# Fourteen of the 27 low-part subtractions of the first weights on GpSimd instead of VectorE

## The chip, the cores and the metric

The kernel runs on one core of one Trainium2 chip. The metric is the device time of one execution in microseconds (us). The profile was taken of one execution by the hardware profiler. The engines go by these names: PE is TensorE, DVE is VectorE, ACT is ScalarE, POOL is GpSimd, SP is the engine that issues nearly all DMAs.

## What is computed

Three layers follow one another. The first is a linear attention with a state that decays at every step:

```
for t in range(768):                      # batch 4, 8 heads, head size 48
    cur   = u[h] * k[t] (outer) v[t]
    y[t]  = r[t] @ (state + cur)
    state = w[t] * state + k[t] (outer) v[t]
```

Its result, laid out as 3072 tokens by 384, is the input of `(sigmoid(x @ w_gate) * (x @ w_val)) @ w_out` with 1536 hidden columns, and that of `relu(x @ w_in)**2 @ w_out` with 2048. All arrays are float32.

## The kernel before

The time axis is cut into six chunks of 128 steps (index c), and the eight heads into four pairs (index g). One chunk of one pair is a unit, numbered n = 4c + g. The attention of a unit is written as sums over blocks, with five levels of pairs of blocks (functions `set_aside` on ACT, line 967, `next_level` on DVE, line 1314, `pair_levels` on PE). PE then leaves the products of neighbouring blocks in PSUM, ACT copies the far ones to the tile `att` (`take_far`, line 1017), and DVE copies the near ones: `near_weights_early` (line 1368) in the first chunk, three predicated copies of 128 partitions, and `near_weights` (line 1344) later, eight predicated copies and four plain ones of few partitions. Each of these copies reads PSUM; a predicated one also reads a mask in SBUF. All count on the semaphore `near.sem`, twelve to a unit (in the first chunk four for each copy).

The products of the two later layers are made in three passes of float32r (`three`, line 792): every float32 operand is split in a high part, which ACT casts, and a low part, which is the operand less its high part:

```
def split_lo(lo, src, hi, ready):
    return tt(lo, src, hi.bitcast(F32), SUB).then_inc(ready, 1)
```

The weights of the second layer are loaded in nine pieces of 128 x 1536 (for each quarter group q of hidden columns: gate, value, output). Each piece is split in thirds, so there are 27 splits of 128 x 512, numbered i. ACT casts the high part (`split_weights`, line 1118, semaphore `whi_ready`), DVE subtracts (`weights_lo`, line 1502, semaphore `wlo_ready`). Both tensors that DVE reads there lie in SBUF.

Where the splits stand in the order of work: in the first chunk only the attention runs. At the end of the units n = 1, 2, 3 DVE makes the low parts 3n-3 to 3n-1, and ACT makes the high ones after its `take_keys`. Then DVE makes the low parts of the first x tile (`split_tile`), whose source is in PSUM. From the second chunk on, the attention of chunk c is interleaved with the second layer of chunk c-1, in 36 slots (nine for each unit). PE takes a gate product, a value product and an output product in turn (`up`, line 797, `down`, line 812), and puts the pair levels of a unit in its slot 5 and the last product of the attention in its slot 8. In the second chunk each of the slots 5 to 22 also has one split, i = slot + 4, on ACT and on DVE (`split_in_chunk`, line 379). ACT does it ahead of the attention's share of the slot, DVE behind it. PE waits for all low parts of a piece before it first uses it; the pieces are first used at the slots 0, 1, 5, 12, 13, 17, 24, 25 and 29.

The waits are written out by hand, and each engine works through its list in order. SP loads the pieces 0 to 2 at the start and two more after each unit of the first chunk. POOL makes constants in the first 10 us (memsets and selects, line 581 on) and does nothing after.

Of the kernel before, what the change touches and what calls it, by code (L numbers as in the profile page):

```python
# [22 lines left out]
F32 = mybir.dt.float32  # L23
F32R = mybir.dt.float32r
I32 = mybir.dt.int32
ALU = mybir.AluOpType
# [18 lines left out]
def at_least(eng, sem, value):  # L45

    if isinstance(value, int) and value <= 0:
        return
    eng.wait_ge(sem, value)


def build_program(nc, r, k, v, w, u, moe_w_gate, moe_w_val, moe_w_out, moe2_w_in, moe2_w_out, out):
# [22 lines left out]
    PARTS = 3  # L75
# [11 lines left out]
    with ctx:  # L87
# [147 lines left out]
        def sem(name):  # L235
            return ctx.enter_context(nc.semaphore(name))
# [39 lines left out]
        w_in = [sem(f"w_in{i}") for i in range(PARTS * NQ)]  # L276
        whi_ready = sem("whi_ready")
        wlo_ready = sem("wlo_ready")

        gate_done = sem("gate_done")  # L280
        val_done = sem("val_done")
# [90 lines left out]
        def third_of(i):  # L372

            if i < FIRST_SPLITS:
                return thirds_of_piece(pieces1[i // THIRDS], i % THIRDS)
            i -= FIRST_SPLITS
            return thirds_of_piece(pieces2[i // THIRDS], i % THIRDS)

        def split_in_chunk(slot):

            i = PARTS * THIRDS + slot - FIRST_SPLIT_SLOT
            return i if PARTS * THIRDS <= i < FIRST_SPLITS else None

        def splits_at_end(f, part):

# [4 lines left out]
            return []  # L390

        FIRST_SPLIT_SLOT = 5
        X3_SPLIT_AT = 6

        def landed(i):
# [182 lines left out]
        def _(pool):  # L578
# [27 lines left out]
                                                     channel_multiplier=sign))  # L606
            assert done[0] == CONST_DONE

# [2 lines left out]
        def _(pe):  # L614
# [168 lines left out]
            def transpose_rest(c, last):  # L783
# [5 lines left out]
                pe.wait_ge(y_ready, (c + 1) * G)  # L789
                transpose_x(c, 2)  # L790

            def three(o, a_hi, a_lo, b_hi, b_lo, first, last):
                mm(o, a_hi, b_hi, start=first, stop=False, skip_group_check=True)  # L793
                mm(o, a_hi, b_lo, start=False, stop=False, skip_group_check=True)  # L794
                return mm(o, a_lo, b_hi, start=False, stop=last, skip_group_check=True)  # L795

            def up(m, f, part):


                if f > 0:  # L800
                    pe.wait_ge((sig_ready, g_ready)[part], m * F1 + f)
                q, cols = f // QF, slice(f % QF * P, (f % QF + 1) * P)
                if isinstance(m, int) and m == 0 and f % QF == 0:
                    pe.wait_ge(wlo_ready, THIRDS * (PARTS * q + part + 1))
                for c in range(KC):
                    if f == 0 and part == 0:
                        pe.wait_ge(xlo_ready, m * KC + c + 1)
                    last = three(psum[:, GATE + part, :], w1_hi[q][:, part, c, cols], w1_lo[q][:, part, c, cols],
                                 x_hi[:, c, :], x_lo[:, c, :], c == 0, c == KC - 1)
                last.then_inc((gate_done, val_done)[part], 1)  # L810

            def down(m, f):

                if isinstance(m, int) and m == 0 and f % QF == 0:
                    pe.wait_ge(wlo_ready, THIRDS * PARTS * (f // QF + 1))
                pe.wait_ge(glo_ready, m * F1 + f + 1)
                for i in range(KC):
                    cols = slice(i * P, (i + 1) * P)
                    last = three(psum[:, i, :], w2_hi[:, f, cols], w2_lo[:, f, cols],
                                 g_hi[:, f % 2, :], g_lo[:, f % 2, :], f == 0, f == F1 - 1)  # L820
                last.then_inc(down_done, 1)
# [72 lines left out]
            def hidden(t, f, parity):  # L894
                if f == 0:
                    pe.wait_ge(x3lo_ready, (t + 1) * KC)
                if isinstance(t, int) and t == 0 and f % QF == 0:
                    pe.wait_ge(wlo_ready, FIRST_SPLITS + THIRDS * (f // QF + 1))
                if isinstance(t, int) and t == 0 and h_bank(f) == VAL:
                    pe.wait_ge(g_ready, NC * F1)  # L900
                at_least(pe, q_ready, t * F2 + f - 3 if f >= 3 else t * F2)
                cols = slice(f * P, (f + 1) * P)
                for c in range(KC):
                    last = three(psum[:, h_bank(f), :], w3_hi[:, c, cols], w3_lo[:, c, cols],
                                 x3_hi[parity][:, c, :], x3_lo[parity][:, c, :], c == 0, c == KC - 1)
                last.then_inc(h_done, 1)

            def project(t, f, first_tile, at_end=False):
                if first_tile and f % QF == 0:
                    pe.wait_ge(wlo_ready, FIRST_SPLITS + THIRDS * (NR + f // QF + 1))  # L910
                if first_tile and f == 0:
                    pe.wait_ge(x2_ready, NC * KC)
                pe.wait_ge(qlo_ready, t * F2 + f + 1)
                _, s_hi, s_lo = squares(f)
                for j in range(J):
                    if f == 0 and j < J // 2:
                        at_least(pe, o_ready, t * (J // 2))
                    elif f == 0:
                        at_least(pe, o_ready2, t * (J // 2))
                    cols = slice(j * P, (j + 1) * P)  # L920
                    last = three(psum[:, j, 0:DM], s_hi[:, cols], s_lo[:, cols],
                                 w4_hi[:, f, :], w4_lo[:, f, :], f == 0, f == F2 - 1)
                    if at_end:
                        last.then_inc(end_done, 1)
                if not at_end:
                    last.then_inc(out_done, 1)
# [25 lines left out]
        def _(act):  # L952
# [165 lines left out]
            def split_weights(i):  # L1118

                if i % THIRDS == 0:  # L1120
                    act.wait_ge(*landed(i))
                raw, hi, _ = third_of(i)
                split_hi(hi, raw, whi_ready)
# [33 lines left out]
            def chunk(c, m, first=False, last=False):  # L1157
                first_slots(c, m)
                for g in range(G):
                    for slot in range(5 if g == 0 else 0, SLOTS):  # L1160
                        feed(m, FPU * g + slot // 3, slot % 3)
                        if first and split_in_chunk(g * SLOTS + slot) is not None:
                            split_weights(split_in_chunk(g * SLOTS + slot))
                        attention(c, g, slot, last)
                for i in range(KC):
                    split_block(c, i)
                if not last:
                    take_rf((c + 1) * G, FAR)
                    take_totals((c + 1) * G, GATE)
                    set_aside((c + 1) * G, 2)  # L1170
                store_tile(m)
# [71 lines left out]
        def _(dve):  # L1243
# [198 lines left out]
            def first_chunk():  # L1442

                work_in_blocks(0, 0, W_STEPS + F_STEPS + G_STEPS)
                for n in range(G):
                    def ahead(*names):
                        work_in_blocks((n + 1) // G, (n + 1) % G, names)

                    if n == 0:
                        work_in_blocks(0, 0, PAIR_STEPS[:2])  # L1450
                    next_level(n, 2)
                    if n == 0:
                        work_in_blocks(0, 0, PAIR_STEPS[2:3])
                    else:
                        ahead("rw", "ww")
                    next_level(n, 3)
                    if n == 0:
                        work_in_blocks(0, 0, PAIR_STEPS[3:5])
                    else:
                        ahead("rww", "kw", "total")  # L1460
                    next_level(n, 4)
                    if n == 0:
                        work_in_blocks(0, 0, PAIR_STEPS[5:])
                    else:
                        ahead("rF1", "rF2", "rF3")
                    next_level(n, 5)
                    if n == 0:
                        ahead(*W_STEPS, *F_STEPS)
                    ahead(*G_STEPS)
                    next_level(n, 6)  # L1470
                    first = PAIR_STEPS if n + 1 < G else PAIR_STEPS[:3]
                    ahead(*first)
                    result_in_blocks(dve, tt, n, 0, n, 0)
                    result_in_blocks(dve, tt, n, 0, n, 1)
                    near_weights_early(n)
                    ahead(*PAIR_STEPS[len(first):])
                    if n > 0:
                        for i in range(3 * n - 3, 3 * n):
                            weights_lo(i)
                split_tile(0)  # L1480

            def split_lo(lo, src, hi, ready):
# [19 lines left out]
            def weights_lo(i):  # L1502
                dve.wait_ge(whi_ready, i + 1)
                raw, hi, lo = third_of(i)
                split_lo(lo, raw, hi, wlo_ready)
# [94 lines left out]
```

## Time and profile before

| | |
|---|---|
| time, median of 3 runs | 1059.41 us (1058.52 to 1061.77) |
| time of the profiled execution | 1059.08 us |
| span of the profile | 1057.4 us |
| PE busy | 1027.6 us (97%) |
| PEld busy (weight loads, beside PE) | 892.2 us |
| DVE busy | 649.7 us (61%) |
| ACT busy | 504.2 us (48%) |
| POOL busy | 6.8 us, 34 instructions |
| DVE in 40 slices of the span, tenths | 7999987888788878887876344342423424233332 |
| PE in 40 slices of the span, tenths | 7889999999999999999999999999999999999998 |
| granted TensorE clock, mean | 0.995 |

Each digit of a row of slices is the busy share of 26.4 us. DVE is at 0.9 or more in the slices 2 to 5, which end at 132 us, and PE is below 0.9 in the first three. After that PE is at 0.9 or more. Busy times of DVE overlap a little from one instruction to the next, so the spacing of the starts is shorter than the duration of one.

### The profile page before, as it was taken

The page shows a single profiled execution, that of the slowest core. Times are in us where ns is not written, and L with a number is a line of the kernel's source. Part 1 is how long each engine was busy: PE and PEld are TensorE (multiplying, and loading weights), DVE is VectorE, ACT ScalarE, POOL GpSimd, SP SyncE. Part 2 cuts the span into 40 slices and gives each one's busy share as a digit, 9 for nine tenths or more (in the row PEclk, how much of TensorE's full clock was granted, in tenths as well). Part 3 has the DMA queues.
Part 4 walks back from the last instruction along what each step waited for, and adds up shares of the span by engine and source line. Part 5 has one row for each costly group of instructions (what it writes and reads, how often), then busy time and mean ns, then how long its engine had stood idle before and what let it go on. Part 6 is the DMA issues. An engine that isn't in the chain of part 4 may idle for free.

```text
span 1057.4 us, 25185 instructions
## 1 busy us (share of the span) xinstructions
PE 1027.6 (97%) x10320; PEld 892.2 (84%) x10320; DVE 649.7 (61%) x1711; ACT 504.2 (48%) x1134; POOL 6.8 (1%) x34
## 2 busy tenths in 40 slices
PE   7889999999999999999999999999999999999998
PEld 6777778788878878888888888898999989899898
DVE  7999987888788878887876344342423424233332
ACT  6776656556565555556555434332423324233232
POOL 2000000000000000000000000000000000000000
PEclk9999999999999999999999999999999999999999
DMA  6641102111211212122200610001001010010000
GB/s 180 197 137 39 39 16 69 39 39 39 70 39 43 51 55 55 50 50 61 47 17 2 236 62 29 32 1 60 1 1 60 1 60 1 1 60 0 30 0 30
DMA packets 65695, 52.89 MB, mean 50 GB/s; under 512 B 29232, under 2 KB 58032, under 8 KB 65584
## 3 DMA queue, kind: packets, MB, share of 16 engines
q1 hardware_dynamic: 65152, 51.04, 16.4%
q8 instruction: 79, 1.29, 0.5%
q10 hardware_dynamic: 432, 0.30, 0.1%
q14 instruction: 32, 0.26, 0.1%
HBM read 41.88 MB, written 9.44 MB: 49 GB/s over the span
## 4 chain that ended last, share of the span: by engine, by line
PE 83%; DVE 9%; ACT 6%; issue 3%; POOL 0%; DVEq 0%; ACTq 0%; POOLq 0%
PE psum L793 24%; PE psum L795 24%; PE psum L794 24%; PE psum L630 3%; ACT rz L981 2%; PE psum L622 2%; PE psum L703 1%; PE psum L737 1%; PE psum L708 1%; DVE w_lo L1483 1%; DVE rd L1327 1%; PE psum L692 1%; PE psum L774 1%; DVE g_full L1495 1%; PE psum L778 1%
## 5 line engine op out<-in xcount | busy, mean ns | idle before, releaser
L956 ACT CAST g_hi<-g_full 128x512 fp32r<-128x512 f32 x120 | 74.5, 621 | 331.0 <-PE psum L795 193.9
L1483 DVE TENSOR_TENSOR g_lo<-g_full,g_hi 128x512 fp32r<-128x512 f32 x120 | 82.6, 688 | 209.3 <-ACT g_hi L956 209.3
L793 PE MATMUL psum<-x_hi,w_hi 128*128 128x512 f32 x432 | 172.9, 400 | 0.6 <-DVE state L1398 0.6
L794 PE MATMUL psum<-x_lo,w_hi 128*128 128x512 f32 x432 | 168.6, 390 | 0.2 <-issue 0.2
L795 PE MATMUL psum<-x_hi,w_lo 128*128 128x512 f32 x432 | 168.9, 391 | 0.0
L981 ACT ACTIVATE rz<-rd,head_mask 96x256 f32<-96x256 f32 x220 | 99.6, 501 | 20.2 <-DVE rd L1327 20.1
L793 PEld LDWEIGHTS psum<-x_hi,w_hi 128*128 128x128 f32 x432 | 81.6, 189 | 17.2 <-DVE state L1398 1.5
L795 PEld LDWEIGHTS psum<-x_hi,w_lo 128*128 128x128 f32 x432 | 81.4, 188 | 17.5
L794 PEld LDWEIGHTS psum<-x_lo,w_hi 128*128 128x128 f32 x432 | 81.7, 189 | 16.2 <-issue 0.6
L793 PE MATMUL psum<-g_hi,w_hi 128*128 128x512 f32 x216 | 84.5, 391 | 0.0
L795 PE MATMUL psum<-g_hi,w_lo 128*128 128x512 f32 x216 | 84.1, 389 | 0.0
L794 PE MATMUL psum<-g_lo,w_hi 128*128 128x512 f32 x216 | 84.1, 389 | 0.0
L1495 DVE TENSOR_TENSOR g_full<-g_full,psum 128x512 f32<-128x512 f32 x72 | 49.2, 684 | 42.6 <-PE psum L795 42.0
L1131 ACT ACTIVATE g_full<-psum 128x512 f32<-128x512 f32 x72 | 42.8, 595 | 54.7 <-PE psum L795 54.7
L795 PE MATMUL psum<-w_hi,g_lo 128*128 128x384 f32 x192 | 64.4, 336 | 0.0
L793 PE MATMUL psum<-w_hi,g_hi 128*128 128x384 f32 x192 | 64.4, 335 | 0.0
L794 PE MATMUL psum<-w_lo,g_hi 128*128 128x384 f32 x192 | 64.3, 335 | 0.0
L1327 DVE TENSOR_TENSOR rd<-rd,total 96x256 f32<-96x256 f32 x110 | 46.1, 419 | 29.4 <-ACT rz L981 27.9
L795 PE MATMUL psum<-w_hi,q_lo 128*128 128x384 f32 x192 | 64.2, 334 | 0.0
L793 PE MATMUL psum<-w_hi,q_hi 128*128 128x384 f32 x192 | 64.1, 334 | 0.0
L794 PE MATMUL psum<-w_lo,q_hi 128*128 128x384 f32 x192 | 64.1, 334 | 0.0
L630 PEld LDWEIGHTS psum<-rz,ks 96*32 96x32 f32 (+1 forms) x3072 | 40.8, 107 | 26.0 <-ACT ks L988 12.7
(149 smaller groups left out, 2110.6 us busy)
## 6 DMA issues: line engine op xcount, KB each, us to landing
w_raw<-in_moe_w_out SPq DMA_DIRECT2D x7, 768.0 KB, 7.6
vt<-in_v SPq DMA_DIRECT2D x48, 96.0 KB
vn<-in_v SPq DMA_DIRECT2D x48, 96.0 KB, 2.6
x_scratch<-x_out SPq DMA_DIRECT2D x18, 256.0 KB, 2.3
x_in<-x_scratch SPq DMA_DIRECT2D x6, 768.0 KB, 4.8
out_y<-o_sb SPq DMA_DIRECT2D x5, 768.0 KB, 4.0
rt<-in_r SPq DMA_DIRECT2D x39, 96.0 KB
kt<-in_k SPq DMA_DIRECT2D x39, 96.0 KB
```

The lines of the kernel that those rows point to most:

```text
L622: last = nc.tensor.transpose(psum[0:HD, bank, j * P:(j + 1) * P], src[:, j, :, :], ident[:, :])
L630: return mm(place, ks[l][:, b, s0:s1], rz[l][:, b, :, t0:t1], start=True, stop=True)
L692: last = nc.tensor.transpose(psum[:, TR, b * HD:(b + 1) * HD], kd[:, b, :], ident[0:HD, 0:HD])
L793: mm(o, a_hi, b_hi, start=first, stop=False, skip_group_check=True)
L794: mm(o, a_hi, b_lo, start=False, stop=False, skip_group_check=True)
L795: return mm(o, a_lo, b_hi, start=False, stop=last, skip_group_check=True)
L956: return nc.scalar.copy(hi, src).then_inc(ready, 1)
L981: last = nc.scalar.activation(dst, src, ACT.Copy, scale=head_mask[:, head:head + 1])
L1131: nc.scalar.activation(g_full[:, f % 2, :], psum[:, GATE, :], ACT.Sigmoid).then_inc(sig_ready, 1)
L1327: tt(rv, rv, along(t[:, :, 0], [HD, x, h], 2), MUL).then_inc(lev_r.sem, 1)
L1483: return tt(lo, src, hi.bitcast(F32), SUB).then_inc(ready, 1)
L1495: tt(g_full[:, f % 2, :], g_full[:, f % 2, :], psum[:, VAL, :], MUL).then_inc(g_ready, 1)
```

## The change

POOL makes the low parts i = 2, 5, 6 to 8, 9 to 11, 18 to 20 and 24 to 26, fourteen in all, and counts them on a semaphore of its own. Each group waits for the first near copy of its unit (the units 1 to 6). DVE keeps the other thirteen where they were. ACT makes the high parts 9, 10 and 11 all in slot 5 of the second chunk and the later ones two slots earlier than before. PE waits on both semaphores.

```diff
+        wlo_pool = sem("wlo_pool")
...
         def split_in_chunk(slot):
             i = PARTS * THIRDS + slot - FIRST_SPLIT_SLOT
-            return i if PARTS * THIRDS <= i < FIRST_SPLITS else None
+            return i if PARTS * THIRDS <= i < FIRST_SPLITS and i not in ON_POOL else None
...
+        POOL_LO = {1: (2,), 2: (5,), 3: (6, 7, 8), 4: (9, 10, 11), 5: (18, 19, 20), 6: (24, 25, 26)}
+        ON_POOL = [i for thirds in POOL_LO.values() for i in thirds]
+
+        def lo_counts(piece):
+            thirds = range(THIRDS * (piece + 1))
+            on_pool = sum(i in ON_POOL for i in thirds)
+            return len(thirds) - on_pool, on_pool
+
+        def hi_in_chunk(slot):
+            first = PARTS * THIRDS
+            if slot == FIRST_SPLIT_SLOT:
+                return range(first, first + THIRDS)
+            i = first + THIRDS + slot - FIRST_SPLIT_SLOT - 1
+            return range(i, i + 1) if slot > FIRST_SPLIT_SLOT and i < FIRST_SPLITS else range(0)
...
@@ gpsimd
+            for n, thirds in POOL_LO.items():
+                pool.wait_ge(near.sem, near.after(n, 4 if n < G else 1))
+                for i in thirds:
+                    pool.wait_ge(whi_ready, i + 1)
+                    raw, hi, lo = third_of(i)
+                    nc.gpsimd.tensor_tensor(lo, raw, hi.bitcast(F32), ALU.subtract).then_inc(wlo_pool, 1)
...
@@ tensor: up, down, hidden, project
+            def weights_split(piece):
+                by_dve, by_pool = lo_counts(piece)
+                pe.wait_ge(wlo_ready, by_dve)
+                at_least(pe, wlo_pool, by_pool)
...
-                    pe.wait_ge(wlo_ready, THIRDS * (PARTS * q + part + 1))
+                    weights_split(PARTS * q + part)
...
@@ scalar: chunk
-                        if first and split_in_chunk(g * SLOTS + slot) is not None:
-                            split_weights(split_in_chunk(g * SLOTS + slot))
+                        for i in hi_in_chunk(g * SLOTS + slot) if first else ():
+                            split_weights(i)
...
@@ vector: first_chunk
                         for i in range(3 * n - 3, 3 * n):
-                            weights_lo(i)
+                            if i not in ON_POOL:
+                                weights_lo(i)
```

## Rows read from the trace of the kernel before

**Rows 1.** Busy us (x instructions) of: PE, PEld, DVE, ACT, POOL; clock; DMA share, GB/s.
```profile
120.00:140.00 20.00, 18.09 (x180) 14.77 (x183) 18.17 (x53) 13.14 (x31) 0.00 (x0) 1.00 0.19 45
140.00:160.00 20.00, 20.00 (x304) 17.16 (x297) 16.47 (x49) 9.36 (x23) 0.00 (x0) 0.91 0.10 23
```

**Rows 2.** PE in order of time, the entries before which it idled: start, duration, [idle <- releaser].
```profile
85.64 1.93 PE L630 MATMUL psum<-rz,ks 96*32 96x128 f32 x128 [1.77 <-ACT ks L988]
...
112.55 1.70 PE L630 MATMUL psum<-rz,ks 96*32 96x128 f32 x128 [1.48 <-ACT ks L988]
...
118.57 0.50 PE L793 MATMUL psum<-x_hi,w_hi 128*128 128x512 f32 x1 [0.56 <-DVE state L1398]
...
139.76 1.70 PE L630 MATMUL psum<-rz,ks 96*32 96x128 f32 x128 [1.91 <-ACT ks L988]
```

**Rows 3.** Three stretches of 5 us, for the granted clock (third number from the end).
```profile
86.00:91.00 5.00, 5.00 (x141) 4.70 (x133) 4.74 (x13) 3.32 (x9) 0.00 (x0) 0.66 0.02 5
112.00:117.00 5.00, 4.21 (x146) 3.68 (x147) 4.80 (x13) 3.44 (x11) 0.00 (x0) 1.00 0.01 3
141.00:146.00 5.00, 5.00 (x75) 4.46 (x62) 4.84 (x14) 2.28 (x7) 0.00 (x0) 0.66 0.03 6
```

**Rows 4.** DVE in order of time, first chunk.
```profile
38.55 1.12 DVE L1383 COPY_PREDICATED near<-near_mask,psum 128x128 f32<-128x128 int32 x3
39.58 1.89 DVE L1483 TENSOR_TENSOR w_lo<-w_raw,w_hi 128x512 fp32r<-128x512 f32 x3
41.39 0.41 DVE L1327 TENSOR_TENSOR rd<-rd,total 96x256 f32<-96x256 f32 x1
...
68.75 0.35 DVE L1281 TENSOR_TENSOR pairs<-rw,kt 128x192 f32<-128x192 f32 x1
...
70.38 1.89 DVE L1483 TENSOR_TENSOR w_lo<-w_raw,w_hi 128x512 fp32r<-128x512 f32 x3
72.18 1.88 DVE L1483 TENSOR_TENSOR x_lo<-psum,x_hi 128x512 fp32r<-128x512 f32 x3
```

**Rows 5.** ACT in order of time, around the end of the first chunk.
```profile
55.51 1.67 ACT L956 CAST w_hi<-w_raw 128x512 fp32r<-128x512 f32 x3
...
71.52 0.58 ACT L956 CAST x_hi<-psum 128x512 fp32r<-128x512 f32 x1 [1.20 <-PE psum L778]
...
76.94 0.91 ACT L981 ACTIVATE rz<-rd,head_mask 96x256 f32<-96x256 f32 x2 [0.47 <-DVE rd L1327]
```

**Rows 6.** DVE in order of time, second chunk.
```profile
88.62 0.68 DVE L1483 TENSOR_TENSOR w_lo<-w_raw,w_hi 128x512 fp32r<-128x512 f32 x1
...
91.21 2.57 DVE L1359 COPY_PREDICATED att<-near_mask,psum 32x128 f32<-32x128 int32 x8
93.81 1.24 DVE L1364 COPY att<-psum 16x128 f32<-16x128 f32 x4
95.09 1.29 DVE L1483 TENSOR_TENSOR w_lo<-w_raw,w_hi 128x512 fp32r<-128x512 f32 x2
96.41 0.69 DVE L1495 TENSOR_TENSOR g_full<-g_full,psum 128x512 f32<-128x512 f32 x1
97.78 0.69 DVE L1483 TENSOR_TENSOR g_lo<-g_full,g_hi 128x512 fp32r<-128x512 f32 x1 [0.69 <-ACT g_hi L956]
...
157.22 0.69 DVE L1495 TENSOR_TENSOR g_full<-g_full,psum 128x512 f32<-128x512 f32 x1 [2.37 <-PE psum L795]
```

**Rows 7.** ACT in order of time, slots 5 and 6 of the second chunk.
```profile
87.39 1.13 ACT L956 CAST w_hi<-w_raw 128x512 fp32r<-128x512 f32 x2
88.42 0.74 ACT L1021 COPY att<-psum 64x256 f32<-64x256 f32 x2
89.18 1.06 ACT L1026 COPY att<-psum 32x128 f32<-32x128 f32 x4
```

**Rows 8.** POOL, groups by line: busy us, mean ns.
```profile
L603 POOL TENSOR_SCALAR_AFFINE_SELECT near_mask<-near_mask 32x16 f32<-32x16 f32 x24 | 5.5, 231 | 1.6
L590 POOL TENSOR_SCALAR_AFFINE_SELECT ident<-ident 128x128 f32<-128x128 f32 x1 | 0.3, 292 | 0.2 <-POOL near_mask L589 0.2
```

More of the change, by code:

```diff
@@ L814, in down @@
                 if isinstance(m, int) and m == 0 and f % QF == 0:
-                    pe.wait_ge(wlo_ready, THIRDS * PARTS * (f // QF + 1))
+                    weights_split(PARTS * (f // QF) + 2)
                 pe.wait_ge(glo_ready, m * F1 + f + 1)
@@ L897, in hidden @@
                 if isinstance(t, int) and t == 0 and f % QF == 0:
-                    pe.wait_ge(wlo_ready, FIRST_SPLITS + THIRDS * (f // QF + 1))
+                    weights_split(NP1 + f // QF)
                 if isinstance(t, int) and t == 0 and h_bank(f) == VAL:
@@ L909, in project @@
                 if first_tile and f % QF == 0:
-                    pe.wait_ge(wlo_ready, FIRST_SPLITS + THIRDS * (NR + f // QF + 1))
+                    weights_split(NP1 + NR + f // QF)
                 if first_tile and f == 0:
```

## The prediction

> **What bounds the kernel now.** I read the page's slices first. PE is full from the fourth slice on and DVE is full before it, so the change can only matter in the first 140 us, where the thirteen or fourteen moved subtractions stand. The table of stretches says the same in numbers: from 120 to 140 us DVE is busy for 18.17 of 20 us and PE misses 1.9, and from 140 us on PE is busy for 20.00 of 20 [rows 1]. Then I listed the moments at which PE idles behind the start of the second layer (73 us). There are few: 1.77 us, 1.48 us and 1.91 us, each ahead of the last pair level of a unit, released by an ACT copy of `ks` that itself follows DVE's level products, and 0.56 us for DVE's `state` [rows 2]. What PE idles behind 73 us is all that the second chunk can give, together with what the clock costs. In the 5 us after the idle times of 1.77 and 1.91 us the granted clock is 0.66 in the mean, which is a part at the lower of the two levels (1.2 GHz), and after that of 1.48 us it stays at the higher one (2.4 GHz), 1.00 [rows 3]. The first chunk has no PE bound: there DVE's own list is the path, with ACT close beside it.
>
> **What a subtraction costs on DVE.** Three of them and the next instruction start 1.81 us apart (39.58 to 41.39), so one is worth 0.60 us of DVE's list [rows 4]. Fourteen are 8.4 us. That is the most DVE can gain, and the places decide how much of it reaches the end.
>
> **What one costs on POOL.** The trace has no such operation. The nearest rows are selects: 231 ns for 16 elements and 292 ns for 128 [rows 8], a slope of 0.54 ns per element, which gives 0.50 us for 512 elements as the lower end. Four times the 292 ns gives 1.17 us. I take 1.2 us, since two tensors are read. The upper end is twice that, 2.4 us. The Trainium skill (GPSIMD Engine Reference, Elementwise side-by-side cycle accounting) gives about 2.6 cycles per element at 1.2 GHz for a two-input operation, an estimate of 1.1 us for 512; by it the sum below would not change.
>
> **What POOL does to DVE.** No row shows both engines at work on full-size tensors. A DVE instruction that meets a running POOL subtraction may cost nothing, or be held for the rest of it. I take the full hold where DVE reads two SBUF tensors, and nothing where its source is PSUM, and keep no hold at all and a hold of every DVE instruction as the ends. The Trainium skill (SBUF — State Buffer, Who interferes with whom) speaks against a part of this change: a DVE instruction with two SBUF inputs and a GpSimd one that reads SBUF exclude each other, and the later one waits for the whole of the other; one with a single SBUF input is free. No row here shows it. By it the second group of the first chunk brings next to nothing and the groups of the second chunk stay whole, which is the way I chose.
>
> **First chunk, units 1 and 2 (one subtraction each).** The first near copy ends about 38.9, POOL runs from 39.0 to 40.2, and DVE's next subtraction would start at 39.58 [rows 4]. Held, it loses 0.6 us and had won 0.6 us: zero, or 0.6 without a hold. What unit 2 wins meets ACT: its three casts run from 55.51 to 57.18 [rows 5], and its next work is the level that DVE's first product behind the group releases, at about 57.2. So what unit 2 wins beyond 0.1 us is lost there anyway. I take 0.1 us for both, of 0 to 0.7.
>
> **First chunk, unit 3 (three).** DVE's list shrinks by 1.8 us (70.38 to 72.18), but the last low part of x needs the cast of 71.52, ready at 72.1 [rows 4, 5]. It starts there instead of at 73.4, so 1.3 us remain, and then ACT at 76.94 had idled only 0.47 us for DVE [rows 5]: ACT is late next. POOL works from 68.1 to 71.7. There DVE has two short products of two SBUF tensors (68.75 and the one behind), then a sum and x, whose source is PSUM. Holds of 0.5 to 1.7 us there come out of the 0.5 us in which DVE would wait for 71.52 anyway and the 0.8 us beyond what ACT lets through. I take 0.4 us, of 0 to 0.5.
>
> **Second chunk, unit 4 (i = 9 to 11).** Number 9 at 88.62 stands ahead of the near copies, and its 0.6 us would start them at 90.6. But ACT now has four casts instead of two ahead of its far copies (0.52 us each from 87.39 to 88.42), so these start at 89.46 instead of 88.42 and end near 91.25 instead of 90.2 [rows 7]. The near copies wait for them. They start where they did, 91.21, or 0.1 us later. Numbers 10 and 11 stood behind the near copies: 1.3 us from 95.09 to 96.41 go, so g_full comes 1.2 us earlier [rows 6]. POOL starts at 91.6 and ends at 95.2; the copies cover it to 95.05 (93.81 + 1.24), and g_full (source PSUM) and the wait of 0.69 us for ACT cover it to 96.5 [rows 6]. So there is no hold up to 1.6 us for one subtraction. The shift of 1.1 us reaches the next pair levels, where PE idled 1.48: 1.1 us.
>
> **Unit 5 (18 to 20).** One stood ahead of `state`, so PE's 0.56 us there go; ACT's casts ahead of the far copies are two, as before. I take 0.5 us. Two stood behind the near copies (1.2 us), and of unit 6's list 24 and 25 go as well ahead of the pair levels (1.2 us), and two casts of ACT. That is 3.0 us with the first one, against an idle time of 1.91 us of which 0.5 us moves earlier with PE. The need is 2.4 us, so the whole 1.91 us goes [rows 2]: 1.9 us. What is late next is PE itself.
>
> **The clock.** From 141 to 146 us PE is busy throughout and on the path [rows 1, 3], at a mean clock of 0.66. It does there the work of 5 x 0.66 = 3.3 us, so the low clock costs 1.7 us. Without the idle time this goes. DVE follows, because it had to wait 2.37 us for PE at 157.22 [rows 6] and is 3.6 us shorter itself. The idle of 1.77 us in unit 4 stays, and the low clock behind it is not on the path today. Behind 140 us all is PE's, so a shift stays to the end.
>
> **The edits that cost nothing.** The wait that PE gets on a second semaphore: a slot is 3 us long (85.64 to 112.55 are nine [rows 2]), the groups of the units 4, 5 and 6 begin in the slots 6, 15 and 24, and PE first uses them in the slots 12, 24 and 29, at least 15 us later. The group of unit 3 begins at 68.1 and is used in slot 5, near 82. POOL's own waits for `whi_ready` are met: every cast stands at least a slot ahead of its near copies. SP's list isn't touched. Behind POOL's waits nothing is queued but its own subtractions.
>
> **The sum.** 0.1 + 0.4 + 1.1 + 0.5 + 1.9 + 1.7 = 5.7 us off the profiled execution's 1059.08 us, which lies 0.3 us below the median of the runs: 1053.4 us. I call changes within 0.3% (3.2 us) no change, as about what a measurement of this kernel can tell.
>
> **Rivals.** (a) *Only part arrives.* The clock falls all the same, for another wait of PE now or then, or the order on ACT (four casts ahead of `take_far`) costs more than it seems. Without the 1.7 us and with half of the 1.1 and 0.5 the sum is 3.2 us: 1055.9, and with a further hold in the first chunk 1057. For it: three PE waits stood at the same place in three units, so the chain through ACT may be little shorter than DVE's. Against it: unit 7, with no subtractions, has none of them. (b) *No hold at all.* Units 1 and 2 give 0.7 us instead of 0.1: 1052.8. (c) *POOL is slow and DVE pays.* At 2.4 us for one, a group runs 7.2 us, from 91.6 to 98.8, while the cover ends at 96.5 [rows 6]. DVE then meets a running subtraction twice in each later group, some 3 us against the 1.2 us won, three times, of which unit 6's is in PE's shadow: +3.6. The units 1 and 2 lose 1.8 and win 0.6 each: +2.4. Unit 3's group ends at 75.3 against a cover to about 72.7: +2. PE's idle and low clock stay. That is 8 us slower, 1067. It decides from about 1.6 us for one on; at 2.0 us the gains and losses meet near 1059. The same sign comes if DVE's predicated copies are held too: 3.6 us of hold a group against 1.8 won is +1.8 in the units 4 and 5 each, and 1063. (d) *The change doesn't do what it says*, for POOL's groups start late: then PE would wait at slot 5, 12, 24 or 29. The margins of 10 us and more, worked out above, speak against it.
>
> **How the numbers follow.** The forecast with (b) has 0.57, (a) 0.28, (c) 0.13, (d) 0.02. Part of (a) is still more than 3.2 us faster. That makes faster 0.62, same 0.25, slower 0.13. The forecast alone would span 1051.5 to 1055.5; the range reaches over (a) and into the mild end of (c): 1050.5 to 1060.5.
>
> **What would show it.** Durations of POOL's subtraction near 1.2 us, spaced as closely. In the units 4 to 6 the twelve near copies still take 3.84 us, and DVE's entry behind them starts at once. DVE's 0.60 us spacing is stretched only at the first subtraction of the units 1 and 2 and at the product behind unit 3's near copies. PE's idle times before the last pair level in units 5 and 6 are below 0.5 us, and the clock stays at 1.00 behind 140 us. Far copies of unit 4 end about 1 us later against `g_hi`. It would be wrong if near copies are stretched, if a POOL subtraction takes over 1.6 us, or if PE still idles 1.5 us at those two places.

## The result, and the profile after

The changed kernel takes 1053.77 us in the median of five runs (1052.26 to 1054.62), against 1060.86 us for the kernel before in its five (1058.52 to 1062.95). The ratio is 0.9943 with a 95% interval of 0.9926 to 0.9960, which is 4 to 8 us faster. 1053.4 was predicted. The profiled execution took 1052.26 us, with a span of 1050.3 us.

The head of the page of the kernel after, busy us by engine, and its chain of waits by engine:

```profile
PE 1022.1 (97%) x10320; PEld 887.4 (84%) x10320; DVE 643.4 (61%) x1697; ACT 504.9 (48%) x1134; POOL 24.5 (2%) x48
...
PE 88%; DVE 5%; ACT 5%; issue 2%; POOL 0%; DVEq 0%; ACTq 0%; POOLq 0%
```

DVE's share of the chain was 9% and is 5%. The table of stretches of the kernel after has the columns of [rows 1] and [rows 3]:

```profile
120.00:140.00 20.00, 20.00 (x311) 16.90 (x310) 18.13 (x55) 14.90 (x37) 0.32 (x1) 1.00 0.10 26
140.00:160.00 20.00, 20.00 (x269) 16.62 (x270) 16.28 (x51) 11.81 (x28) 3.48 (x3) 1.00 0.10 22
...
85.00:90.00 5.00, 5.00 (x140) 4.28 (x133) 4.14 (x12) 4.28 (x11) 0.00 (x0) 1.00 0.02 5
...
135.00:140.00 5.00, 5.00 (x152) 4.55 (x152) 4.87 (x15) 2.44 (x8) 0.32 (x1) 1.00 0.02 3
```

PE is now full from 120 us on, where it missed 1.9 us of 20 before, and no low clock is seen at either of the two places. These are all of PE's entries of the second chunk with more than 0.3 us of idle time ahead, up to 150 us, to be read against [rows 2]:

```profile
84.45 1.70 PE L659 MATMUL psum<-rz,ks 96*32 96x128 f32 x128 [1.71 <-ACT ks L1023]
...
110.23 1.70 PE L659 MATMUL psum<-rz,ks 96*32 96x128 f32 x128 [1.44 <-ACT ks L1023]
113.86 0.39 PE L828 MATMUL psum<-x_hi,w_hi 128*128 128x512 f32 x1 [0.77 <-issue]
```

The waits of 1.91 us in unit 6 and of 0.56 us for `state` are gone. That of unit 5, which should have gone too, is still 1.44 us. POOL in order of time:

```profile
38.31 1.27 POOL L636 TENSOR_TENSOR w_lo<-w_raw,w_hi 128x512 fp32r<-128x512 f32 x1 [28.84 <-DVE near L1418]
53.54 1.27 POOL L636 TENSOR_TENSOR w_lo<-w_raw,w_hi 128x512 fp32r<-128x512 f32 x1 [13.96 <-DVE near L1418]
67.16 3.86 POOL L636 TENSOR_TENSOR w_lo<-w_raw,w_hi 128x512 fp32r<-128x512 f32 x3 [12.35 <-DVE near L1418]
90.56 3.79 POOL L636 TENSOR_TENSOR w_lo<-w_raw,w_hi 128x512 fp32r<-128x512 f32 x3 [19.55 <-DVE att L1394]
115.90 3.78 POOL L636 TENSOR_TENSOR w_lo<-w_raw,w_hi 128x512 fp32r<-128x512 f32 x3 [21.54 <-DVE att L1394]
139.68 3.80 POOL L636 TENSOR_TENSOR w_lo<-w_raw,w_hi 128x512 fp32r<-128x512 f32 x3 [20.00 <-DVE att L1394]
```

One subtraction is 1.27 us, and three follow each other within 3.78 to 3.86 us. DVE in order of time, the entries that answer to [rows 4] and [rows 6]:

```profile
37.87 1.13 DVE L1418 COPY_PREDICATED near<-near_mask,psum 128x128 f32<-128x128 int32 x3
38.90 1.82 DVE L1519 TENSOR_TENSOR w_lo<-w_raw,w_hi 128x512 fp32r<-128x512 f32 x2
40.65 0.41 DVE L1362 TENSOR_TENSOR rd<-rd,total 96x256 f32<-96x256 f32 x1
...
67.81 0.83 DVE L1316 TENSOR_TENSOR pairs<-rw,kt 128x192 f32<-128x192 f32 x1
68.56 1.32 DVE L1324 TENSOR_TENSOR pairs<-rww,kt 128x96 f32<-128x96 f32 x1
...
70.99 1.88 DVE L1519 TENSOR_TENSOR x_lo<-psum,x_hi 128x512 fp32r<-128x512 f32 x3
...
90.19 2.60 DVE L1394 COPY_PREDICATED att<-near_mask,psum 32x128 f32<-32x128 int32 x8 [0.98 <-ACT att L1061]
92.83 1.24 DVE L1399 COPY att<-psum 16x128 f32<-16x128 f32 x4
94.10 0.69 DVE L1531 TENSOR_TENSOR g_full<-g_full,psum 128x512 f32<-128x512 f32 x1
95.47 0.69 DVE L1519 TENSOR_TENSOR g_lo<-g_full,g_hi 128x512 fp32r<-128x512 f32 x1 [0.69 <-ACT g_hi L991]
...
150.82 0.69 DVE L1531 TENSOR_TENSOR g_full<-g_full,psum 128x512 f32<-128x512 f32 x1 [1.67 <-PE psum L830]
```

Read it in this order. The near copies beside three running subtractions take 2.60 and 1.24 us, as before (2.57 and 1.24). The products behind unit 3's near copies take 0.83 and 1.32 us, where they took 0.35 and 0.25 before (0.35 in [rows 4], the other here). Both read two SBUF tensors while POOL runs. Two subtractions of DVE beside POOL's last 0.6 us take 1.82 us, where an unheld pair took 1.29 [rows 6]. And ahead of unit 4's near copies stands a wait of 0.98 us for ACT's far copies, which was not there. The second product in the kernel before:

```profile
69.02 0.25 DVE L1289 TENSOR_TENSOR pairs<-rww,kt 128x96 f32<-128x96 f32 x1
```

**Where the 7.1 us of span went.** The starts of like entries in both profiles give four parts. Unit 1's near copies start at 37.87 instead of 38.55, and nothing of the change has run by then: 0.7 us that belong to the execution, not to the change. From there to unit 4's last pair level (84.45 instead of 85.64) another 0.5 us go, the first chunk's part. From there to the sum of pairs of unit 8, which starts at 180.6 instead of 187.0, the stretch is 96.15 us instead of 101.36: 5.2 us. From there to the end it is 869.7 instead of 870.4, 0.7 us; three further profiles of the kernel before (e9 to e11 below) have 869.8, 870.3 and 870.7 there, and two further ones of the changed kernel 869.4 and 870.6, so this is scatter. The change's own part is 5.7 us between these two profiles. The first profile has two low clocks in the second chunk and the changed kernel's has none. Against e9, a profile of the kernel before that has none there either, the own part is 4.9 us (0.5 and 4.4).

### The profile page after: what moved, and what is told of

It reads as the page before. It is cut to its first block, busy times and chain, and to the rows that moved or that the text cites. A ratio compares the mean times of both kernels' runs of the same rounds, so it can differ in the third digit from the quotient of the medians.

```text
span 1050.3 us, 25193 instructions
## 1 busy us (share of the span) xinstructions
PE 1022.1 (97%) x10320; PEld 887.4 (84%) x10320; DVE 643.4 (61%) x1697; ACT 504.9 (48%) x1134; POOL 24.5 (2%) x48
## 3 DMA queue, kind: packets, MB, share of 16 engines
q8 instruction: 79, 1.29, 0.5%
## 4 chain that ended last, share of the span: by engine, by line
PE 88%; DVE 5%; ACT 5%; issue 2%; POOL 0%; DVEq 0%; ACTq 0%; POOLq 0%
PE psum L828 25%; PE psum L830 25%; PE psum L829 25%; PE psum L659 3%; ACT rz L1016 2%; PE psum L651 2%; PE psum L732 2%; PE psum L737 1%; PE psum L766 1%; PE psum L721 1%; DVE rd L1362 1%; PE psum L803 1%; PE psum L807 1%; PE psum L696 0%; DVE a_blk L1329 0%
```

## The experiments

Each ratio is to the kernel before, timed on the same chip.

**The changed kernel again, twice**, as the partner of the others.

> The changed kernel again, on the chip of the next three, so that they can be compared with it. Both theories: 5.5 to 7.5 us faster than before, and DVE's two products behind unit 3's near copies last 0.8 and 1.3 us as in the first profile.

Measured: 1054.03 us, ratio 0.9950 (0.9930 to 0.9969). The medians differ by 5.3 us, a little less than the 5.5 to 7.5 expected. The two products last 0.83 and 1.32 us again.

> The changed kernel once more, to be compared with the next three on their chip: 5 to 7 us faster than before.

Measured: 1054.29 us, ratio 0.9946 (0.9932 to 0.9960). The gain repeats: 5.3 and 6.3 us by the medians. The two profiles differ in one thing that matters for unit 5. The second one has a low clock behind unit 4, the first one has not. PE's entries there, first of the run e1, then of e5:

```profile
85.91 1.70 PE L659 MATMUL psum<-rz,ks 96*32 96x128 f32 x128 [1.70 <-ACT ks L1023]
111.67 1.70 PE L659 MATMUL psum<-rz,ks 96*32 96x128 f32 x128 [1.44 <-ACT ks L1023]
```

```profile
85.45 2.04 PE L659 MATMUL psum<-rz,ks 96*32 96x128 f32 x128 [1.71 <-ACT ks L1023]
111.30 1.70 PE L659 MATMUL psum<-rz,ks 96*32 96x128 f32 x128 [0.43 <-ACT ks L1023]
```

The two pair levels are 25.8 us apart in both, since DVE and ACT set that. PE comes later where its clock was low, and idles 0.43 us instead of 1.44.

**POOL in the second chunk only.**

```diff
-        POOL_LO = {1: (2,), 2: (5,), 3: (6, 7, 8), 4: (9, 10, 11), 5: (18, 19, 20), 6: (24, 25, 26)}
+        POOL_LO = {4: (9, 10, 11), 5: (18, 19, 20), 6: (24, 25, 26)}
```

> POOL makes only the groups of the units 4, 5 and 6; DVE makes 2, 5, 6, 7 and 8 again, in their old places. Theory A (what POOL wins in the first chunk is nearly given back as holds of DVE): 0.4 to 0.6 us slower than the changed kernel, so 5.5 to 6.5 us faster than before. Theory B (the 3.0 us that DVE's list gets shorter there arrive): 2.5 to 3 us slower than the changed kernel.

Measured: 1053.99 us, ratio 0.9942 (0.9923 to 0.9961), beside 1054.03 for the changed kernel. Theory B's 2.5 us are excluded. The profiles show theory A's half microsecond: both start unit 1's near copies at 39.3 or 39.4 and have the same low clocks, and x_lo starts at 72.95 instead of 72.45. The medians (0.04 us apart) don't resolve it. Five subtractions moved in the first chunk are worth 0.5 us of the 3.0 that they take off DVE's list.

**ACT's new order alone.**

```diff
-        POOL_LO = {1: (2,), 2: (5,), 3: (6, 7, 8), 4: (9, 10, 11), 5: (18, 19, 20), 6: (24, 25, 26)}
+        POOL_LO = {}
```

> ACT makes its casts in the new order (9, 10, 11 in one slot, the rest two slots earlier), DVE makes all 27 low parts as before, POOL none. Theory A (the gain is DVE's shorter list): no gain, and unit 4 later, since its far copies come 1 us later against its g_hi while DVE arrives as before: 0 to 0.5 us slower than before. Theory B (the gain is that the casts come earlier and DVE no longer waits for them): 2 us or more faster than before.

Measured: 1058.58 us, ratio 0.9991 (0.9972 to 1.0011). No gain is resolved, and theory B's 2 us lie within the interval, so the profile has to decide. PE's idle times in it:

```profile
92.12 0.50 PE L828 MATMUL psum<-x_hi,w_hi 128*128 128x512 f32 x1 [0.73 <-DVE state L1433]
113.50 1.70 PE L659 MATMUL psum<-rz,ks 96*32 96x128 f32 x128 [2.13 <-ACT ks L1023]
...
140.21 1.70 PE L659 MATMUL psum<-rz,ks 96*32 96x128 f32 x128 [1.42 <-ACT ks L1023]
```

The waits are all there. That of unit 6 is half a microsecond shorter than the 1.93 us of the kernel before in run e9 below, which has no low clock there either; ACT had two casts fewer ahead of it. From unit 5's sum of pairs to unit 8's this kernel takes 83.5 us, the kernel before 83.8 (e9) and the changed one 80.5. In that stretch the order brings 0.3 us and the shorter list of DVE the other 3.0. From unit 4's last pair level on, which takes in the four casts ahead of the far copies, it is 100.4 against 100.5 in e9 and 96.15 in the changed kernel: there the order alone brings 0.1 us. POOL's groups with ACT's old order were not run, so whether they need the new one stays open.

**The groups begun behind the last near copy.**

```diff
-                pool.wait_ge(near.sem, near.after(n, 4 if n < G else 1))
+                pool.wait_ge(near.sem, near.after(n, 12))
```

> Each POOL group waits for the last near copy of its unit instead of the first, so it meets the g_lo, w_lo and block products of DVE. Theory A (a running POOL subtraction holds every DVE instruction with two SBUF tensors): the units 4 and 5 lose 1.5 to 2.4 us each, the first chunk about 1 us more, in all 3 to 5 us slower than the changed kernel; long entries of DVE behind the near copies. Theory B (DVE's holds in unit 3 were something else, and the place of the groups does not matter): within 0.5 us of the changed kernel.

Measured: 1059.10 us, ratio 0.9987 (0.9969 to 1.0004), 5.1 us slower than the changed kernel by the medians, at the upper end of theory A. Nothing of the gain is left. DVE in order of time in unit 4, and POOL's entries there and in unit 5:

```profile
99.49 0.69 DVE L1531 TENSOR_TENSOR g_full<-g_full,psum 128x512 f32<-128x512 f32 x1
100.86 1.75 DVE L1519 TENSOR_TENSOR g_lo<-g_full,g_hi 128x512 fp32r<-128x512 f32 x1 [0.69 <-ACT g_hi L991]
102.53 1.78 DVE L1519 TENSOR_TENSOR w_lo<-w_raw,w_hi 128x512 fp32r<-128x512 f32 x1
...
99.54 4.22 POOL L636 TENSOR_TENSOR w_lo<-w_raw,w_hi 128x512 fp32r<-128x512 f32 x3 [25.49 <-DVE att L1399]
127.00 4.22 POOL L636 TENSOR_TENSOR w_lo<-w_raw,w_hi 128x512 fp32r<-128x512 f32 x3 [23.24 <-DVE att L1399]
```

This is the clearest sight of the hold. g_full, which reads one tensor in SBUF and one in PSUM, runs beside POOL in 0.69 us. g_lo and w_lo, which read two in SBUF, take 1.75 and 1.78 instead of 0.69, and POOL's three take 4.22 instead of 3.79. POOL's first subtraction runs beside g_full and holds nothing. The two behind it take turns with DVE, and each costs one of DVE's instructions 1.06 to 1.09 us. The near copies of unit 4 and of unit 5 start at 95.61 and 123.08, 27.47 us apart, against 25.34 in the changed kernel (90.19 and 115.53): the 2.13 us are about what the two holds come to. From unit 4's last pair level (89.87) to unit 8's sum (190.1) it is 100.2 us, against 96.15: 4.1 us of the 5.1. PE idles 3.32 us ahead of unit 5's last pair level there, and a low clock follows (from 119.2 us), so a part of the 4.1 us may be the clock's and not the holds'. The first chunk of this profile also holds 3.9 us, in entries of over 1 us, in which PE waits for nothing shown. Run e10 of the kernel before has 3.5 us of them and the first profile 1.9, so I make nothing of them; how much the late groups cost in the first chunk isn't separated.

The Trainium skill (SBUF — State Buffer, Who interferes with whom) says that a DVE instruction with two SBUF inputs and a GpSimd one that reads SBUF exclude each other, and that one with at most one SBUF input, outside the modes in which DVE uses both of its ports, is free. The traces agree: 1.06 to 1.09 us of hold in the one case, 0.69 and 2.60 us without one in the other.

**Idle matmuls in PE's waits.** Twelve ahead of the last pair levels of the units 4, 5 and 6 of the kernel before:

```diff
                 if slot == 5:
+                    if isinstance(n, int) and n in (4, 5, 6):
+                        pe.wait_ge(rd_ready, n + 1)
+                        stay_awake(TR, 12)
                     pair_levels(n)
```

> The kernel before, with 12 idle matmuls of 128 columns (about 1.2 us) ahead of the last pair levels in the units 4, 5 and 6 of the second chunk, where PE idles 1.5 to 1.9 us; their results are overwritten. No work moves between engines. Theory A (the idle times pull the clock down, and what is lost behind unit 6 is on the path): no low clock from 80 to 150 us, and 0.8 to 1.7 us faster than before. Theory B (the clock is of no account, all of the gain is DVE's list): within 0.5 us of before, or slower by up to 1 us because the idle matmuls are in front of the pair levels.

Measured: 1067.83 us, ratio 1.0086 (1.0061 to 1.0111), 7.2 us slower. Neither theory. The clock does stay high from 80 to 150 us. I had sized the twelve at 1.2 us, and they are 2.84 us, so each unit's pair levels start 0.8 to 1.0 us late. And PE stalls later, in code that the edit does not touch, with nothing released that it waited for (PE of this kernel in order of time):

```profile
284.48 0.38 PE L622 MATMUL psum<-ident,kg 128*96 128x128 f32 x2 [2.62 <-issue]
...
389.40 0.38 PE L622 MATMUL psum<-ident,kg 128*96 128x128 f32 x2 [2.63 <-issue]
```

Up to unit 11's sum of pairs the kernel is 0.7 us early (253.1 against 253.8), and 3.8 us late at the first sum behind the first of these stalls (291.6 against 287.8), 6.5 us late behind the second (395.4 against 388.9). A low clock follows the first stall and not the second:

```profile
285.00:290.00 5.00, 5.00 (x17) 3.93 (x16) 0.52 (x2) 2.55 (x6) 0.00 (x0) 0.66 0.02 6
...
389.00:394.00 5.00, 4.60 (x22) 3.82 (x22) 0.66 (x2) 2.97 (x6) 0.00 (x0) 1.00 0.11 39
```

At the stalled transpose the kernel is 2.4 us late (284.48 against 282.13), and when the clock is high again 3.9 us (288.58 against 284.66). That low clock costs PE 1.6 us, and nearly all of it is still there at the next sum. The run's whole time says nothing on what the clock is worth in the second chunk. So the question was put again in a smaller way.

**Eight idle matmuls in unit 6 alone, and the kernel before three times more.**

```diff
+                    if isinstance(n, int) and n in (6,):
+                        pe.wait_ge(rd_ready, n + 1)
+                        stay_awake(TR, 8)
```

> The kernel before with 8 idle matmuls (1.9 us by the 2.84 us that 12 took) ahead of unit 6's last pair level alone, where PE idles 1.91 us. Theory A: no low clock between 140 and 146 us, and at the first sum of the unit 8 (187.0 us in the first profile) the kernel is 0.7 to 1.7 us early. Theory B: not early. To the end the time may still be longer, if PE's stream stalls in the later chunks as it did twice with 12 in three units.

Measured: 1060.66 us, ratio 1.0001 (0.9986 to 1.0017). Its profile, with a span of 1056.4 us, happens to be that of the kernel before up to unit 6: near copies at 38.56, 53.91, 67.72 and 91.22 us (38.55, 53.90, 67.72 and 91.21 in the first profile), the same low clocks at 11.7 and 86.8 us, and the sum of unit 7 at 153.7 in both. Only the low clock behind unit 6 is missing (a stretch as in [rows 3], then PE's next entry with a wait):

```profile
141.00:146.00 5.00, 4.54 (x80) 3.63 (x67) 4.86 (x14) 3.26 (x9) 0.00 (x0) 1.00 0.03 5
...
145.20 0.50 PE L796 MATMUL psum<-x_hi,w_hi 128*128 128x512 f32 x1 [0.46 <-DVE state L1401]
```

The same two of PE's products, first in the first profile, then in this one:

```profile
144.69 0.47 PE L793 MATMUL psum<-x_hi,w_hi 128*128 128x512 f32 x1
...
146.84 0.39 PE L793 MATMUL psum<-x_hi,w_hi 128*128 128x512 f32 x1
```

```profile
143.19 0.40 PE L796 MATMUL psum<-x_hi,w_hi 128*128 128x512 f32 x1
...
146.00 0.39 PE L796 MATMUL psum<-x_hi,w_hi 128*128 128x512 f32 x1
```

The sum of pairs of unit 8 comes at 186.2 instead of 187.0 us: the low clock there was worth 0.8 us, and not the 1.7 of [rows 3]. The low clock has put PE 1.5 us behind (144.69 against 143.19). Without it PE runs into a wait of 0.46 us for DVE's `state`, which the low clock had covered, and from 146.84 against 146.00 on the difference is 0.8. So theory A's condition is met, at the lower end of its price. The medians do not show these 0.8 us.

> The kernel before, profiled again. The phase of the clock's drops differs between executions, DVE's list does not. Theory A (the low clock behind unit 6 is on the path): where a profile shows no low clock between 140 and 146 us, the time from PE's last pair level of unit 6 to the end is 1.2 to 1.7 us shorter than the 917.6 us of the first profile. Theory B: it is the same within 0.3 us.

Measured: 1059.59 us. There is no low clock from 80 to 150 us. From its last pair level (140.77) to unit 8's sum (187.2) it is 46.4 us, against 47.2 in the first profile (139.76 to 187.0): 0.8 us again. To the end it is 917.1 against 917.6; the part behind 187 us scatters by as much as this. That is neither theory A's 1.2 to 1.7 nor theory B's nothing. Where the clock stays high in the units 4 to 6, PE idles more (PE of this run in order of time):

```profile
113.56 1.70 PE L630 MATMUL psum<-rz,ks 96*32 96x128 f32 x128 [1.89 <-ACT ks L988]
...
140.77 1.70 PE L630 MATMUL psum<-rz,ks 96*32 96x128 f32 x128 [1.93 <-ACT ks L988]
```

> The same as the run before it: with the low clock behind unit 6 about 917.6 us from its last pair level to the end, without it 916.0 to 916.5 (theory A), or 917.6 either way (theory B).

> The same again, so that executions with and without the low clock behind unit 6 can stand side by side.

Measured: 1061.87 and 1057.72 us. Both have a low clock behind unit 6, and one more behind unit 5 (from 116.1 and 112.4 us), with idle times of 1.86 to 1.92 us ahead of each. The stretch to unit 8's sum is 47.1 us in both, 0.1 to 0.2 less than in the first profile. To the end it is 917.4 and 916.9 us, and e9 without the low clock has 917.1, so the time to the end does not separate the two theories. None of the four profiles of the kernel before has more than two of its three idle times followed by a low clock, and which ones differs.

**Far copies first.** Two of the four casts go behind them:

```diff
             first = PARTS * THIRDS
-            if slot == FIRST_SPLIT_SLOT:
-                return range(first, first + THIRDS)
+            if slot in (FIRST_SPLIT_SLOT, FIRST_SPLIT_SLOT + 1):
+                return range(first + slot - FIRST_SPLIT_SLOT, first + slot - FIRST_SPLIT_SLOT + 1)
...
                         attention(c, g, slot, last)
+                        if first and g == 0 and slot == FIRST_SPLIT_SLOT + 1:
+                            for i in range(PARTS * THIRDS + 2, PARTS * THIRDS + 4):
+                                split_weights(i)
```

> As the changed kernel, but ACT makes only the casts 9 and 10 ahead of the far copies of unit 4 and the casts 11 and 12 directly behind them. Theory A (four casts ahead of the far copies cost DVE the wait of 0.98 us at its first near copy): this wait goes, PE's idle time in unit 5 falls from 1.44 us to about 0.5, and the kernel is 0.6 to 1.0 us faster than the changed one. Theory B (the wait hides behind another that PE has anyway): the same time as the changed kernel.

Measured: 1053.85 us, ratio 0.9945 (0.9929 to 0.9960), beside 1054.29 for the changed kernel. In the profile the mechanism is as theory A has it (DVE, then PE, in order of time):

```profile
90.86 2.60 DVE L1397 COPY_PREDICATED att<-near_mask,psum 32x128 f32<-32x128 int32 x8
...
86.16 1.70 PE L659 MATMUL psum<-rz,ks 96*32 96x128 f32 x128 [1.69 <-ACT ks L1023]
110.90 1.70 PE L659 MATMUL psum<-rz,ks 96*32 96x128 f32 x128 [0.65 <-ACT ks L1023]
```

DVE's wait ahead of the near copies is gone, PE's in unit 5 falls from 1.44 to 0.65 us, and from unit 4's last pair level to unit 8's sum it is 95.1 us, against 96.0 in e1, which has low clocks at the same places. The 0.9 us are in the profile, and the whole time shows 0.4 us, less than the runs scatter.

**Number 12 on POOL as well**, on top of the last one.

```diff
+        POOL_LO = {1: (2,), 2: (5,), 3: (6, 7, 8), 4: (9, 10, 11, 12), 5: (18, 19, 20), 6: (24, 25, 26)}
```

> As the kernel with the far copies first, with number 12 on POOL too: four subtractions of 1.27 us in unit 4's group, 5.1 us in all. Theory A (cover up to DVE's g_lo, 5.0 us behind the start of the group): DVE's list is 0.6 us shorter, at most 0.3 us of hold at g_lo, PE's idle time in unit 5 goes to about 0: 0.2 to 0.5 us faster than with three. Theory B (the fourth meets g_lo and holds it for its whole length): 0.5 us slower than with three.

Measured: 1053.31 us, ratio 0.9940 (0.9922 to 0.9958). POOL and DVE in order of time:

```profile
90.72 5.04 POOL L636 TENSOR_TENSOR w_lo<-w_raw,w_hi 128x512 fp32r<-128x512 f32 x4 [18.50 <-DVE att L1397]
...
95.66 0.69 DVE L1522 TENSOR_TENSOR g_lo<-g_full,g_hi 128x512 fp32r<-128x512 f32 x1 [0.69 <-ACT g_hi L991]
```

The four end at 95.76 and g_lo starts at 95.66 without a hold, so theory B's price is not paid. But theory A's gain doesn't show either: the stretch from unit 4's last pair level to unit 8's sum is 95.0 us, the same as with three within 0.1, and PE still idles 0.44 us in unit 5, then 0.91 us for nothing shown, and is full behind it. This kernel has the lowest median of all, 1.0 us below the changed kernel on its chip, which the intervals do not separate.

## Why the prediction held, and where it did not

The sum was 5.7 us, and the change's own part in the profile is 5.7 us. That they agree so closely is luck: two of the sum's terms were mis-sized by 0.9 us each, in opposite directions, and the medians of the three timings differ by 7.1, 5.3 and 6.3 us. One sign was read wrongly as well.

- *POOL's subtraction*, taken at 1.2 us: 1.27. The estimate of 1.1 us that stands beside it was 0.2 us low. The upper end of 2.4 was far off, and with it rival (c).
- *The hold*, taken as full for two SBUF tensors and nothing for PSUM: as taken in kind. The late groups show it directly, with 1.06 to 1.09 us for a subtraction of 1.27. Without that, the near copies as a place for the groups would be worth nothing, and with late groups the whole gain is lost.
- *Units 1 and 2*, 0.1 us: the spacing of their near copies and of the next ones fell by 0.06 and 0.20 us (15.35 to 15.29 and 13.82 to 13.62), 0.26 in all. In unit 1 the hold is seen and takes 0.5 of the 0.6 us. In unit 2 the loss isn't where I put it: ACT's next work behind its casts waits 0.91 us for DVE in the changed kernel (at 56.33), so nothing is lost there. Of the 0.6 us, 0.1 goes in a hold and 0.3 in DVE's wait ahead of its second near copy (0.48 us instead of 0.19).
- *Unit 3*, 0.4 us: 0.25 us, from its near copies (0.94 us early) to x_lo (1.19 us early). The limit that I named, ACT behind x_lo, is not what is late. The two held products cost 0.48 and about 1.07 us of the 1.8, which leaves 0.25. I had them within my range of 0.5 to 1.7 us, but let them come out of time that was free. The size was off by 0.15 us, and the cause was wrong.
- *Unit 4*, 1.1 us with 0.1 lost at the far copies: the near copies lost 0.17 us against unit 3, behind a wait of 0.98 us on ACT, and g_full is 1.29 us earlier against them. As forecast. The 0.6 us of number 9 were lost there, and two casts put behind the far copies bring them back in the profile (e7).
- *Units 5 and 6*, 0.5 and 1.9 us: this term was too small. With the clock high in both, the stretch from unit 4's last pair level to unit 8's sum is 100.5 us before (e9, 86.68 to 187.2) and 96.15 after. That is 4.4 us, where the units 4 to 6 had 3.5 in my sum. I had read PE's waits for ACT and DVE in a profile with two low clocks, where they are 3.95 us behind unit 4's last pair level. In e9 they are 5.03 (0.74, 1.89, 1.93 and 0.47), and 1.44 of them are left after. These waits make 3.6 of the 4.4 us; the other 0.8 stands in no wait that I can name.
- *The clock*, 1.7 us: this is the step that failed. It is worth 0.8 us (e12 against the first profile, and e9 again). I took the work that PE lost for time on the path. PE lost 1.5 us of work, but the wait for DVE's `state` was 0.5 us behind, so PE could not have used all of it. Over the whole stretch to unit 8's sum the same is seen: PE idles 4.2 us in the first profile and 5.8 in e9, and the rest of the stretch is 97.2 and 94.7 us. The two low clocks slow PE by 2.5 us, and 1.7 us of that comes out of its waits. So what this term had too much, the term before it had too little. That the low clock behind unit 4 costs nothing is as forecast: 100.5 us with it (e12) and without it (e9).
- *The sign for unit 5.* I wrote that it would be wrong if PE still idled 1.5 us before the last pair level there. It idles 1.44 us in two of the three profiles of the changed kernel and 0.43 in the one that has a low clock behind unit 4. My number came from a profile with that low clock, in which PE arrived late at unit 5. The pair level comes earlier all the same, as DVE and ACT set that point: an idle time of PE says how early PE was, not only how late its releaser.

Of the rivals, (b), no hold, and (c), a slow POOL, are excluded by the durations. (a) holds in part: the loss at the far copies is real, 0.17 us where 0.1 was forecast, and half of what the clock was to give is missing. A low clock for another wait, the other half of (a), is in none of the three profiles of the changed kernel behind the units 5 and 6. (d) did not occur.

What stays open is why PE stalls for 2.6 us in some layouts of its code, what ACT's new order adds beside POOL's groups, and the 0.8 us above.

## What to carry to other kernels

A subtraction moved from DVE to POOL paid here only where DVE meanwhile did work with at most one tensor in SBUF: nine of fourteen gave nearly all of the gain, and the same fourteen begun behind the near copies instead of beside them gave none. Look for such a stretch (here the copies out of PSUM) and check that POOL's group fits in it, 3.8 us of work beneath 3.84 us of copies and one g_full. When the clock is low in a stretch, take from the work lost the waits that appear once it is high: the low clock cost 0.8 us where a wait stood close behind, and 1.6 us at the stall of the run e6, where none did.

## What the runs showed that was not expected

PE stalled twice for 2.6 us, each time at the same kind of transpose and far from the edit, when 36 idle matmuls were added to its list, and the kernel was 7 us slower although it had been 0.7 us early behind the edit. None of the other profiles has such a stall behind the first two chunks. In the first chunk entries of this kind of over 1 us differ from one execution to the next, from 0 to 3.9 us in all. Whoever adds to PE's list should compare stretches behind the edit before reading the whole time.

Idle times of PE of 1.4 to 1.9 us are followed by a low clock in some executions of the same kernel and not in others: unit 5's 1.89 us in e9 were not, 1.92 us in e11 were. A single profile does not tell which.
